# Log decays of the scan summed in split form, with new orders of the engines' work

## What was changed

From the second batch on, `high_log` (ACT) copies the logs of a half batch to a float32r tile and `low_log` (DVE) subtracts that from the logs into a second one. `cumulate_logs` multiplies both with `trir`, in place of one float32 product with `tri`. In a slot, two of three `round_angle` steps go from DVE to ACT, and DVE has four `copy_k` in place of three, ACT two in place of three. The orders of all five engines in `first()` and in `slot()` are other ones. In the begin, some first products go from DVE to POOL, ACT gets one rounding, DVE takes two `copy_x`, and the first gates are loaded with a semaphore for each part. Loads of q and k wait for one more semaphore.

```diff
+        logs = [sb(f"log{i}", [P, WP], R32, on=pl) for i in "hl"]
...
             def cumulate_logs(b, r, j):
...
+                elif j == 0 and not later(b):
+                    pe.wait_ge(lm_done, steps_of(b, r))
                 elif j == 0:
-                    pe.wait_ge(lm_done, steps_of(b, r))
+                    pe.wait_ge(tri_done, 1)
+                    pe.wait_ge(logh_done, n - PARTS + 1)
+                    pe.wait_ge(logl_done, n - PARTS + 1)
...
-                nc.tensor.matmul(log_bank(b, r, j)[:, 0:C], tri[:, :], chunk(tb, r * CP + j), start=True,
-                                 stop=True).then_inc(g_ps, 1)
+                if not later(b):
+                    last = nc.tensor.matmul(log_bank(b, r, j)[:, 0:C], tri[:, :], chunk(tb, r * CP + j), start=True,
+                                            stop=True)
+                else:
+                    for i, t in enumerate(logs):
+                        last = nc.tensor.matmul(log_bank(b, r, j)[:, 0:C], trir[:, :], t[:, j * C:(j + 1) * C],
+                                                start=(i == 0), stop=(i == 1))
+                last.then_inc(g_ps, 1)
...
+            def high_log(b, r):
+                n = PARTS * b + r
+                act.wait_ge(lm_done, steps_of(b, r))
+                act.wait_ge(g_ps, b * NC + r * CP)
+                nc.scalar.activation(logs[0][:, :], part(tb, r), ACT.Copy).then_inc(logh_done, 1)
...
+            def round_angle(b, r, j):
+                c = r * CP + j
+                act.wait_ge(f_ps, b * NC + c + 1)
+                if is_first(b, r) and j == 0:
+                    act.wait_ge(rmin_done, 1)
+                nc.scalar.activation(chunk(re, c), bF[:, 0:C], ACT.Identity, bias=bias[:, 2:3]).then_inc(rnd_done, 1)
...
+            def low_log(b, r):
+                dve.wait_ge(logh_done, PARTS * b + r - PARTS + 1)
+                nc.vector.tensor_tensor(logs[1][:, :], part(tb, r), logs[0][:, :].bitcast(F32),
+                                        ALU.subtract).then_inc(logl_done, 1)
```

More of the change, by code:

```diff
@@ L87, in mixer @@
         ident = sb("ident", [P, P])
-        bias = sb("bias", [P, 2])
+        bias = sb("bias", [P, 3])
         sel = sb("sel", [P, B * H])
@@ L102, in mixer @@
         xx = sb("xx", [P, W])
+        pl = ExitStack()
+        logs = [sb(f"log{i}", [P, WP], R32, on=pl) for i in "hl"]
+        pl.close()
         xt = sb("xt", [P, KT, S])
@@ L202, in mixer @@
         g_in = [sem(f"g_in{r}") for r in range(PARTS)]
-        g_first = [sem(f"g_first{j}") for j in range(CP - 1)] + g_in[0:1]
+        re_first = [sem(f"re_first{j}") for j in range(CP)]
+        im_first = [sem(f"im_first{j}") for j in range(CP)]
         q_in = [sem(f"q_in{r}") for r in range(PARTS)]
@@ L221, in mixer @@
         angh_done, angl_done = sem("angh_done"), sem("angl_done")
+        logh_done, logl_done = sem("logh_done"), sem("logl_done")
         g_ps, f_ps = sem("g_ps"), sem("f_ps")
@@ L305, in steps_of, with gates_in @@
             return PARTS * b + r + CP if j is None else j + 1
+        def gates_in(b, r):
+            return b * 32 + (32 if r else 0)
         def first_product(eng, ops, of_k, j, step):
@@ L326, in phase1 @@
                 slot(B - 1, r, (B - 1, 1) if r == 0 else None, None)
+                yield
         def whole_angles(b):
@@ L396, in scores @@
                     pe.wait_ge(a_done, b * 2 * NC + 2 * (c - 1) + j + 1)
+                elif j == 1:
+                    pe.wait_ge(e_done, 2 * CP)
                 for n in range(HB):
@@ L405, in state_step @@
                     pe.wait_ge(v_in[c // CP], b * 16 + 16)
+                if not later(b) and c < CP:
+                    pe.wait_ge(k_first[c], 3)
                 if c > 0 or later(b):
@@ L421, in outputs @@
                     pe.wait_ge(x_done, b * NC + c)
+                elif j == 0:
+                    pe.wait_ge(e_done, 2 * (CP - 1))
                 pe.wait_ge(a_done, b * 2 * NC + 2 * c + 1 + j)
@@ L494, in first @@
                 transposes(0, 0, 0)
+                transposes(0, 0, 1)
                 cumulate_angles(0, 1, 0)
-                transposes(0, 0, 1)
+                state_step(0, 0)
                 transposes(0, 0, 2)
-                state_step(0, 0)
+                transposes(0, 0, 3)
+                cumulate_angles(0, 1, 1)
+                scores(0, 0, 0)
+                scores(0, 0, 1)
                 chunk_decays(0, 0)
[L500 to L503, removed]
                 cumulate_angles(0, 1, 2)
                 transposes(0, 1, 0)
-                cumulate_logs(0, 1, 1)
[L507 to L513, removed]
+                transposes(0, 1, 1)
+                state_step(0, 1)
+                transposes(0, 1, 2)
+                cumulate_logs(0, 1, 0)
+                transposes(0, 1, 3)
+                outputs(0, 0, 0)
+                cumulate_logs(0, 1, 1)
                 outputs(0, 0, 1)
                 transposes(0, 2, 0)
-                state_step(0, 1)
+                cumulate_logs(0, 1, 2)
+                scores(0, 1, 0)
+                scores(0, 1, 1)
+                state_step(0, 2)
                 transposes(0, 2, 1)
-                scores(0, 1, 1)
                 transposes(0, 2, 2)
                 outputs(0, 1, 0)
+                outputs(0, 1, 1)
+                transposes(0, 2, 3)
                 chunk_decays(0, 1)
-                transposes(0, 2, 3)
                 scores(0, 2, 0)
-                outputs(0, 1, 1)
+                scores(0, 2, 1)
                 transposes(0, 3, 0)
                 transposes(0, 3, 1)
[L527 to L530, removed]
                 outputs(0, 2, 0)
                 outputs(0, 2, 1)
+                transposes(0, 3, 2)
+                transposes(0, 3, 3)
             def count_good():
@@ L545, in slot @@
                 transposes(b, first + 1, 0)
+                scores(b, first, 0)
                 if stage_b:
                     cumulate_angles(*stage_b, 0)
+                transposes(b, first + 1, 1)
+                scores(b, first, 1)
+                outputs(b, first, 0)
+                transposes(b, first + 1, 2)
                 state_step(b, first)
-                transposes(b, first + 1, 1)
-                scores(b, first, 0)
                 if stage_b:
                     cumulate_angles(*stage_b, 1)
-                transposes(b, first + 1, 2)
-                if stage_b:
                     cumulate_logs(*stage_b, 0)
                 transposes(b, first + 1, 3)
+                outputs(b, first, 1)
                 if stage_b:
+                    cumulate_logs(*stage_b, 1)
                     cumulate_angles(*stage_b, 2)
-                    cumulate_logs(*stage_b, 1)
-                scores(b, first, 1)
-                outputs(b, first, 0)
+                transposes(b, first + 2, 0)
                 if stage_b:
@@ L564, in slot @@
                 scores(b, first + 1, 0)
-                transposes(b, first + 2, 0)
                 transposes(b, first + 2, 1)
-                outputs(b, first, 1)
+                transposes(b, first + 2, 2)
                 state_step(b, first + 1)
+                scores(b, first + 1, 1)
+                outputs(b, first + 1, 0)
+                outputs(b, first + 1, 1)
+                transposes(b, first + 2, 3)
+                scores(b, first + 2, 0)
                 if stage_b:
                     chunk_decays(*stage_b)
[L571 to L576, removed]
+                scores(b, first + 2, 1)
+                outputs(b, first + 2, 0)
+                outputs(b, first + 2, 1)
                 if r == 0:
@@ L820, in log_re @@
             def log_re(b, r, j=None):
-                act.wait_ge(g_in[r] if j is None else g_first[j], b * 32 + 32)
+                if j is None:
+                    act.wait_ge(g_in[r], gates_in(b, r))
+                else:
+                    act.wait_ge(re_first[j], 16)
                 nc.scalar.activation(piece(ta, r, j), piece(re, r, j), ACT.Ln).then_inc(lr_done, 1)
@@ L919, in first @@
                 log_re(0, 0, 2)
+                log_tangent(0, 0, 0)
                 inverse_re(0, 0, 2)
-                log_tangent(0, 0, 0)
                 angle_tables()
@@ L925, in first @@
                 gate_tables()
+                inverse_magnitude(0, 0, 0)
                 log_tangent(0, 0, 1)
+                log_denominator(0, 0, 0)
+                log_re(0, 1)
                 log_tangent(0, 0, 2)
-                inverse_magnitude(0, 0, 0)
-                log_denominator(0, 0, 0)
+                inverse_re(0, 1)
                 inverse_magnitude(0, 0, 1)
@@ L932, in first @@
                 log_denominator(0, 0, 1)
-                log_re(0, 1)
+                decays(0, 0, 0)
                 absolutes(0, 0, 0)
-                inverse_re(0, 1)
                 log_denominator(0, 0, 2)
-                decays(0, 0, 0)
-                decays(0, 0, 1)
                 angle_tables()
```

(223 more changed lines are left out.)

24 lines of the change are left out of this document (8 added, 16 removed).

## The program it belongs to

```python
def _attn_ref(q, k, v, a_re, a_im):
    mag = np.sqrt(a_re * a_re + a_im * a_im)
    scale = np.minimum(mag, 0.999) / (mag + 1e-06)
    a_re_n, a_im_n = (a_re * scale, a_im * scale)
    ...
    for t in range(S):
        ar, ai = (a_re_n[:, :, t, :, None], a_im_n[:, :, t, :, None])
        new_re = ar * S_re - ai * S_im
        new_im = ar * S_im + ai * S_re
        kv = np.einsum('bhd,bhe->bhde', k[:, :, t], v[:, :, t])
        S_re, S_im = (new_re + kv, new_im)
        y[:, :, t] = np.einsum('bhd,bhde->bhe', q[:, :, t], S_re)

def _moe_ref(x, w_theta, w_tok_r, w_tok_i, w_ch):
    theta = x @ w_theta
    zr, zi = x * np.cos(theta), x * np.sin(theta)
    u = x + einsum('ts,bsd->btd', w_tok_r, zr) + einsum('ts,bsd->btd', w_tok_i, zi)
    return u + np.maximum(u @ w_ch, 0.0)

def _moe2_ref(x, w_val, conv_w, w_out):
    gate = 1.0 / (1.0 + np.exp(-causal_conv(x, conv_w)))
    return (gate * (x @ w_val)) @ w_out
```

## Where the time went without the edit

| | |
|---|---|
| time, median of 3 runs | 565.06 us (564.96 to 566.7) |
| profiled execution | 566.51 us, its span 564.8 us, mean granted clock 0.985 |
| PE busy | 527.5 us (93%) |
| DVE busy | 397.5 us (70%) |
| ACT busy | 355.5 us (63%) |
| POOL busy | 236.3 us (42%) |
| chain that ended last | PE 65%, DVE 15%, issue 5%, ACT 4% |

### Profiler output for the unedited kernel

How to read it: one execution, slowest core, us unless ns; L and a number is a source line. 1 busy time by engine, 2 the same in 40 slices (tenths; PEclk the granted TensorE clock), 3 DMA queues, 4 the chain that set the end, 5 groups by cost and what they waited for, 6 DMA issues and landing times.

```text
span 564.8 us, 10157 instructions
## 1 busy us (share of the span) xinstructions
PE 527.5 (93%) x3738; PEld 487.4 (86%) x3738; DVE 397.5 (70%) x608; ACT 355.5 (63%) x584; POOL 236.3 (42%) x196
## 2 busy tenths in 40 slices
PE   1798899999999999999999999999999999999986
PEld 0367787887788888999999999999899999899985
DVE  4888799999899866788238983049971189940592
ACT  7997878888888875785237762246851168632243
POOL 1063080716254352862455722346440475323342
PEclk9899799999999999999999999999999999999988
DMA  9708939190918374010020010120100110101002
GB/s 232 186 3 314 232 138 229 59 245 12 249 37 214 99 181 139 3 42 1 1 80 6 1 42 1 44 84 2 42 1 1 63 62 0 43 1 42 1 1 89
DMA packets 63227, 45.46 MB, mean 80 GB/s; under 512 B 51152, under 2 KB 58064, under 8 KB 62928
## 3 DMA queue, kind: packets, MB, share of 16 engines
q1 hardware_dynamic: 63184, 44.91, 27.8%
HBM read 35.40 MB, written 9.44 MB: 79 GB/s over the span
## 4 chain that ended last, share of the span: by engine, by line
PE 65%; DVE 15%; issue 5%; ACT 4%; DVEq 0%; POOL 0%; ACTq 0%
PE bank L628 14%; PE bank L630 13%; PE bank L629 13%; PE bank L399 6%; DVE gate L1665 5%; PE bank L387 5%; PE bank L409 4%; PE bank L427 3%; PE bank L450 2%; PE bank L432 2%; DVE gate L1697 2%; PE bank L476 2%; DVE gate L1588 1%; PE bank L472 1%; DVE gate L1580 1%
## 5 line engine op out<-in xcount | busy, mean ns | idle before, releaser
L1646 DVE TENSOR_TENSOR x<-bank,xt 128x384 f32<-128x384 f32 x24 | 13.4, 557 | 92.2 <-PE bank L630 92.2
L1862 POOL TENSOR_TENSOR qq<-qq,ta 128x384 f32<-128x384 f32 x21 | 31.5, 1507 | 97.5 <-DMA qq<-q_dram 43.4
L1665 DVE SCALAR_TENSOR_TENSOR gate<-x,cw,gate 128x384 f32<-128x384 f32 x72 | 56.4, 841 | 0.0
L1889 POOL TENSOR_TENSOR ul<-x,uh 128x384 fp32r<-128x384 f32 x24 | 24.0, 1018 | 75.1 <-ACT uh L1127 75.1
L399 PEld LDWEIGHTS bank<-qt,kt 96*128 96x128 f32 x384 | 48.1, 194 | 6.6 <-issue 3.2
L399 PE MATMUL bank<-qt,kt 96*128 96x128 f32 x384 | 51.7, 281 | 1.4 <-issue 1.4
L628 PE MATMUL bank<-wtrh,zch 128*128 128x384 f32 x144 | 48.4, 336 | 0.7 <-DVE im L1582 0.6
L630 PE MATMUL bank<-wtrh,zcl 128*128 128x384 f32 x144 | 48.1, 334 | 0.0
L629 PE MATMUL bank<-wtrl,zch 128*128 128x384 f32 x144 | 48.1, 334 | 0.0
L629 PE MATMUL bank<-wtil,zsh 128*128 128x384 f32 x144 | 48.1, 334 | 0.0
L630 PE MATMUL bank<-wtih,zsl 128*128 128x384 f32 x144 | 48.1, 334 | 0.0
(11 more groups left out here) (192 smaller groups left out, 1675.1 us busy)
## 6 DMA issues: line engine op xcount, KB each, us to landing
kk<-k_dram SPq DMA_DIRECT2D x8, 576.0 KB, 5.4
qq<-q_dram SPq DMA_DIRECT2D x8, 576.0 KB, 7.3
vv<-v_dram SPq DMA_DIRECT2D x8, 576.0 KB, 6.4
x_dram<-gate SPq DMA_DIRECT2D x16, 288.0 KB, 4.5
xt<-x_dram SPq DMA_DIRECT2D x4, 1152.0 KB, 5.4
re<-a_re_dram SPq DMA_DIRECT2D x7, 576.0 KB, 4.0
im<-a_im_dram SPq DMA_DIRECT2D x7, 576.0 KB, 5.0
wtr<-w_tr_dram SPq DMA_DIRECT2D x1, 2304.0 KB, 9.3
```

The source lines that it names most:

```text
L1665: nc.vector.scalar_tensor_tensor(half(gatec, i), x2c[:, m, th * TH + n:th * TH + n + TH], cw[:, m, n:n + 1], half(gatec, i), ALU.mult, ALU ...
L1862: last = nc.gpsimd.tensor_tensor(qq[:, hs, 0, :], qq[:, hs, 0, :], one(ta, c), ALU.mult)
```

## A guess before measuring

The prediction took TensorE to bound the half batches (60 to 206 us), and ACT and DVE the begin. Its sum was 565.1 - 4.0 (split) + 1.0 (waits) - 2.0 (begin) = 560.1 us; it predicted 560.0 us, range 554.5 to 565.5.

## Measured

Run time went up by 3.7%.

The changed kernel takes 586.45 us (median of 4 runs, 582.29 to 590.61), the kernel before 565.59 us beside it. The ratio is 1.037, 95% interval 1.0322 to 1.0419: slower by 3.7%. The profiled execution took 584.32 us, its span is 582.6 us.

What follows compares the result with a forecast made beforehand.

Steps and rivals of the forecast that it cites:

- 1.0 us on all waits of the new half batches: Half batches: with DVE nearly as full as PE, part of the gain is lost in waits, perhaps 1 us.
- The rival named: Half batches: DVE at 97% becomes the limit, stalling PE about 1 us each; begin brings nothing; about 567 us; slower overall: 0.13.
- The split's 4.0 us: Log sums, six in each of three batches: a float32r pair replaces a float32 product, PE gains 18 x 0.22 us.
- The begin's 2 us: Begin, up to 60 us: products move from DVE to POOL and first-needed loads go ahead, gaining 2 us; least sure term.
- TensorE sets the pace of the half batches: From 60 to 206 us PE is the limit, busy 140.7 of 146 us, ahead of DVE 132.5 and ACT 122.3.
- the dense layers stay as they are: Dense layers, after the half batches: no change in their time expected.

## Review

### Why the prediction was wrong

It forecast 560.0 us (554.5 to 565.5) and a gain; measured were 586.45 us and a loss of 3.7%.

- **The main cause, which the prediction did not have: GpSimd holds up VectorE.** In the new order VectorE runs the decay of the state right behind the sine product of q. Both read two SBUF operands, and GpSimd asks for its sine product of k during the first. GpSimd goes next, and the decay takes 2.98 us in place of 0.55, in each of six half batches; the copy of k behind it comes late, and TensorE stands still for 2.4 to 2.6 us. Behind some of these gaps its granted clock falls as well (0.58 and 0.50 of full speed over the next 2.4 us behind the first two, 0.72 to 1.00 behind the later ones). With one more wait, which lets GpSimd start only after the decay, and nothing else changed, the kernel took 567.39 us against 586.45: 19.1 of the 20.9 us. Swapping the decay and the sine product in the old kernel alone brought the held decay back (2.97 us) and took it from 565.45 to 606.39 us, of which a part is the sine product's own time ahead of the decay.
- **Which operations are held.** The Trainium skill states in "SBUF — State Buffer", section "Who interferes with whom", that a VectorE instruction with two SBUF inputs contends with a GpSimd instruction that reads SBUF, that one with at most one SBUF input (outside certain modes) does not, and that the port that the two share is an exclusive lock. The traces agree: 2.98 us for the decay, while in the old kernel mask, copy of k and sum of the state, each with an input from PSUM, kept 0.69, 0.68 and 0.54 us under the same GpSimd product. The same section says that the order of issue decides who is held. The held decays fit that; one place in the old kernel does not by its start times, where GpSimd started 0.26 us ahead of a sine product of q and was itself held, 4.11 us against 2.63 at the least.
- **The failed step.** The prediction took durations measured in the old order into the new one as if each operation kept them, compared sums of busy time, and put 1.0 us on all waits of the new half batches. That term is the one that failed: the collision alone cost 19.1 us. The old kernel's trace already had a held decay to warn of it, 3.89 us in the last half batch under a GpSimd product of 5.06.
- **The new orders are slower even with the wait.** With the wait on GpSimd and the logs as one float32 product, the kernel took 568.65 against 565.45 us, 3.2 us more, the new begin included (interval of the ratio 1.0035 to 1.0076). TensorE waits 4.4 us for masks there, mostly behind a step of 128x1 with two SBUF inputs that now stands under the same GpSimd product and takes 0.88 to 1.38 us in place of 0.16.
- **The rival named.** The prediction's way to the other side was VectorE as the limit, by its load, with late masks and copies that stall TensorE by 1 us per half batch, and 567 us. Without the large collision, but with all of the added load, the kernel took 567.39 us, and TensorE waited 5.9 us for masks. The time and the late masks are as the rival had them, but its cause is borne out in part at most: 4.4 of the 5.9 us are there without the added low logs too, so the agreement of the time is partly luck. The rest up to 586.45 us came from two operations that met.
- **The split's 4.0 us (18 sums at 0.22 us) were mis-sized.** On TensorE the saving of about 0.2 us per sum is there, but the time it brings is 1.3 us (567.39 with the split, 568.65 without it, both with the wait on GpSimd; not clear of zero). The likely reason is VectorE, which was then busy 117.1 of 120 us, against 109.8 without the split. Added to the old orders, the split even costs 15.8 us (581.28 against 565.45): TensorE waits 2.8 us per half batch for logs, high copy and low copy in a row. So the old orders could not take the split as it was put in, and the new ones, which hide that chain, brought the collision.
- **The begin's 2 us stay open.** The first products were moved as described, but the transposes that open the first half batch behind the begin start at 62.33 us, where they started at 60.26, so the begin itself was 2.1 us longer and not 2 us shorter. The old kernel then waited 1.62 us for an angle, and by 80.00 us TensorE had been busy 58.3 us in the old kernel and 59.5 in the new one, so by that measure the delay was made good by then. No run changed the begin alone.
- **Right:** TensorE sets the pace of the half batches in the kernel before, and the dense layers stay as they are; they begin 17.1 us later and end with 17.8 us.

### What to carry to other kernels

When an order of work changes, list for each long GpSimd instruction which VectorE instructions will run under it, and mark those with two SBUF inputs: those with at most one took their usual time there, and what TensorE waits for should not stand behind one with two. A wait that makes the engine with slack start later can be worth more than any shortened product; here one wait on GpSimd gave 19 us. Then look at what stands under the moved instruction, as it held a smaller step there. A cheaper product fed by a longer chain through two other engines pays only if that chain is hidden and those engines have room.

### What the runs showed of the hardware

- The held-up operation pays what is left of the other one, and so does everything behind it in its engine's queue: a decay of 0.55 us became 2.98, with GpSimd's product 2.64 us long when it runs undisturbed. Its size does not matter: a step of 128x1 went from 0.16 to as much as 1.37 us.
- A gap of 2.6 us on TensorE could cost more than its length: a group of eight scores that takes 1.06 to 1.13 us took 1.73 at a granted clock of 0.58. When the decay and the sine product were swapped in the old kernel, sixteen scores took 3.78 us, not long behind a gap of 4.0 us, in place of 2.05, and about half of that kernel's 41 us are the clock's, by estimate from its mean. Behind another gap of 2.6 us the clock stayed at 1.00.
- A float32 product of 128x384 holds TensorE's queue for 0.66 us and a pair of float32r ones for 0.44 us, by the starts of what follows.
